# First expert's input assembled in PSUM from early slots and the last block's rows

## What was changed

The slots of expert 0 are read while the last dense block still runs, once the first two blocks are scattered (unfilled slots hold zeros), and split into high and low parts. TensorE brings them transposed into four PSUM banks by matmuls against the identity. The last block's rows, split likewise, are added to the same banks by matmuls against matrices `at_slot` (one for each tile, 128 rows by 384 slots), which have a one where a row's slot is and zeros elsewhere. The gate and token numbers of expert 0 come later, through a small read of their own. The filler matmuls go; the counts are loaded between the new matmuls. Expert 1 to 7 are fed as before. The diff, cut:

```diff
@@ Pool: the low parts of three of the last block's rows, ahead of its scatter
+                    for j in range(POOL_ROWS):
+                        row_low(pool, j, s_rowlo_pool)
+                    for j in range(SLT):
+                        pool.wait_ge(s_slot_in[j], 16)
@@ Sync: slots of expert 0 are read after the first two blocks' scatters
                 if e == 0:
-                    for b in range(NBLK):
+                    for b in range(NBLK - 1):
                         sp.wait_ge(s_scatter[b], 16 * TB)
+                elif e == 1:
+                    sp.wait_ge(s_slots_lo, SLT)
...
+            def load_first_tokens():
+                sp.wait_ge(s_scatter[NBLK - 1], 16 * TB)
+                for j in range(SLT):
+                    sp.dma_start(first_tokens[:, j, :], scratch[j * P:(j + 1) * P, DM:ROW]).then_inc(s_first_tokens, 16)
-            slots_after = {U0 + RING - 1: [0, 1]}
+            slots_after = {U0 + EARLY_SLOTS_AFTER: [0], U0 + RING - 1: [1]}
...
+                if u == U0 + RING - 1:
+                    load_first_tokens()
@@ ScalarE: high parts of the rows (after y_high of the last block) and of the early slots (last three dense steps)
+            def row_high(j):
+                act.wait_ge((s_rowa, s_rowd)[j % 2], 2 * (NBLK - 1) + j // 2 + 1)
+                act.wait_ge(*((s_Y, STEPS) if j else (s_H, STEPS)))
+                act.activation(rows_hi[j][:, :], rows[:, j, 0:DM], ACT.Copy).then_inc(s_rowhi, 1)
+            def slots_early_high(j):
+                act.wait_ge(s_slot_in[j], 16)
+                act.activation(slots_hi[:, j, :], slot_rows[:, j, 0:DM], ACT.Copy).then_inc(s_slots_hi, 1)
...
+                if i >= EARLY_SPLITS:
+                    slots_early_high(i - EARLY_SPLITS)
...
-            count = load_counts(act)
+            count = [load_count(act, n) for n in range(COUNTS_AHEAD)]
@@ DVE: matrices of ones at the slots, low parts, the counts (4 ahead of expert 0, 4 behind its hidden stage)
                     dve.tensor_copy(counts[:, :], r_bank[0][:, TB * E:TB * E + E]).then_inc(s_counts, 1)
+                    dve.wait_ge(s_numbers, 16)
+                    for j in range(TB):
+                        dve.tensor_scalar(at_slot[j][:, :], numbers[:, :], rank_of[:, j:j + 1], None, ALU.is_equal)\
+                           .then_inc(s_at_slot, 1)
+                    for j in range(POOL_ROWS, TB):
+                        row_low(dve, j, s_rowlo_dve)
...
+            def slots_early_low(j):
+                dve.wait_ge(s_slots_hi, j + 1)
+                dve.tensor_tensor(slots_lo[:, j, :], slot_rows[:, j, 0:DM], slots_hi[:, j, :].bitcast(F32),
+                                  ALU.subtract).then_inc(s_slots_lo, 1)
...
+                if e == 0:
+                    take_tokens(0)
+                    for n in range(COUNTS_AHEAD, E):
+                        count.append(load_count(dve, n))
...
-            count = load_counts(dve)
-            take_tokens(0)
+            count = [load_count(dve, n) for n in range(COUNTS_AHEAD)]
@@ TensorE
+            def early_slots(k):
+                pe.wait_ge(s_slots_lo, SLT)
+                pe.wait_ge(s_wide, 1)
+                pe.wait_ge(s_logitTc, NT)
+                dst, cols = bank[2 + k], slice(k * P, (k + 1) * P)
+                for j in range(SLT):
+                    own = slice(j * P, (j + 1) * P)
+                    if j == 0:
+                        pe.matmul(dst[:, 0:CAP], slots_hi[:, j, cols], wide[:, :], start=True, stop=False)
+                    else:
+                        pe.matmul(dst[:, own], slots_hi[:, j, cols], wide[:, 0:P], start=False, stop=False)
+                    pe.matmul(dst[:, own], slots_lo[:, j, cols], wide[:, 0:P], start=False, stop=False)
+            def late_rows(j, k):
+                pe.wait_ge(s_at_slot, j + 1)
+                pe.wait_ge(*((s_rowlo_pool, j + 1) if j < POOL_ROWS else (s_rowlo_dve, j - POOL_ROWS + 1)))
+                dst, cols, end = bank[2 + k][:, 0:CAP], slice(k * P, (k + 1) * P), j == TB - 1
+                pe.matmul(dst, rows_hi[j][:, cols], at_slot[j][:, :], start=False, stop=False)
+                last = pe.matmul(dst, rows_lo[j][:, cols], at_slot[j][:, :], start=False, stop=end)
+                if end:
+                    last.then_inc(s_eT, 1)
...
                     if b == NBLK - 1:
-                        keep_warm_routing(WARM_CHOICE)
+                        early_slots(0)
+                        early_slots(1)
                     ranks(b)
+                    if b == NBLK - 1:
+                        early_slots(2)
+                        early_slots(3)
...
-            count = load_counts(pe, lambda: keep_warm_routing(WARM_ROUTING))
+            count = []
+            pairs = [(j, k) for j in range(TB - 2) for k in range(KT)]
+            pairs += [(j, k) for k in range(KT) for j in (TB - 2, TB - 1)]
+            for n, (j, k) in enumerate(pairs):
+                late_rows(j, k)
+                if n % 2 and len(count) < E:
+                    count.append(load_count(pe, len(count)))
             announced = announce(0)
-            keep_warm_routing(WARM_EXPERTS)
-            for k in range(KT):
-                slot_transposes(0, k)
-                keep_warm_routing(WARM_SLOTS)
             go_on(0, announced, "first", (f"expert0_{WIDTHS[0]}", WIDTHS[0]))
```

More of the change, by code:

```diff
@@ L22, with build @@
 CHUNK, LEFT, RIGHT = 32, 16, 8
-def build(nc, dims, attn_in, mask_in, w_units, w_gate_in, const_in, out):
+def build(nc, dims, attn_in, mask_in, w_units, w_gate_in, const_in, numbers_in, out):
     B, H, S, D, M, E, CAP, DFF, EFF = dims
@@ L73, in build @@
     WARM_FIRST, WARM_SECOND = 40, 35
-    WARM_CHOICE, WARM_ROUTING, WARM_SLOTS = 10, 7, 2
-    WARM_EXPERTS = 24
+    EARLY_SLOTS_AFTER = 9
+    EARLY_SPLITS = STEPS - 3
+    POOL_ROWS = 3
+    COUNTS_AHEAD = 4
     HI_STEPS = (1, 2, 4)
@@ L174, in build @@
         assert slots_at + SLT * ROWP * 4 + 2 * DM * 4 <= XB[2]
+        numbers = at("numbers", [P, CAP], F32, slots_at + SLT * ROWP * 4 + DM * 4)
+        wide = at("wide", [P, CAP], F32R, slots_at + SLT * ROWP * 4 + 2 * DM * 4)
+        assert slots_at + SLT * ROWP * 4 + 2 * DM * 4 + CAP * 4 <= XB[2] and CAP <= DM
+        slots_hi = at("slots_hi", [P, SLT, DM], F32R, gx_at)
+        slots_lo = at("slots_lo", [P, SLT, DM], F32R, gx_at + SLT * DM * 4)
+        assert 2 * SLT * DM * 4 <= g_at - gx_at
+        rows_at = [XB[2] + E_SIZE] + [g_at + j * 2 * DM * 4 for j in range(TB - 1)]
+        assert E_SIZE + 2 * DM * 4 <= x_size[2] and (TB - 1) * 2 * DM * 4 <= misc_at - g_at
+        rows_hi = [at(f"rows_hi{j}", [P, DM], F32R, rows_at[j]) for j in range(TB)]
+        rows_lo = [at(f"rows_lo{j}", [P, DM], F32R, rows_at[j] + DM * 4) for j in range(TB)]
+        at_slot = [at(f"at_slot{j}", [P, CAP], F32R, yT_at + j * CAP * 4) for j in range(TB)]
+        assert TB * CAP * 4 <= 4 * KT * P * 4
         ident = misc("ident", [P, P])
@@ L206, in build @@
         e_token = misc("e_token", [P, E, SLT], I32)
+        first_tokens = misc("first_tokens", [P, SLT, 2])
         bank = [ctx.enter_context(nc.psum_tensor(f"bank{i}", [P, 512], F32)) for i in range(8)]
@@ L217, in build @@
         ey_bank = bank[2:5]
-        et_bank = lambda k: bank[6 + k % 2]
+        et_bank = lambda e, k: bank[6 + k % 2] if e else bank[2 + k]
         gx_sum = bank[6:8]
@@ L279, in build @@
         s_slot_in = [sem(f"s_slot_in{j}") for j in range(SLT)]
+        s_numbers = sem("s_numbers")
+        s_first_tokens = sem("s_first_tokens")
+        s_slots_hi = sem("s_slots_hi")
+        s_slots_lo = sem("s_slots_lo")
+        s_wide = sem("s_wide")
+        s_rowhi = sem("s_rowhi")
+        s_rowlo_pool = sem("s_rowlo_pool")
+        s_rowlo_dve = sem("s_rowlo_dve")
+        s_at_slot = sem("s_at_slot")
         s_eT = sem("s_eT")
@@ L323, in build, with row_low @@
         split_in_slot = {SPLIT_AFTER + u: u for u in range(EARLY)}
+        def row_low(engine, j, done):
+            engine.wait_ge(s_rowhi, j + 1)
+            for x0 in range(0, DM, DM // 2):
+                part = slice(x0, x0 + DM // 2)
+                last = engine.tensor_tensor(rows_lo[j][:, part], rows[:, j, part], rows_hi[j][:, part].bitcast(F32),
+                                            ALU.subtract)
+            last.then_inc(done, 1)
         split_in_step = {u - AHEAD: u for u in range(EARLY, U0)}
@@ L354, in build, with load_count @@
         tiles_of = lambda w: -(-w // P)
[L356 to L362, removed]
+        def load_count(engine, e):
+            if e == 0:
+                engine.wait_ge(s_counts, 1)
+            return engine.value_load(counts[0:1, e:e + 1], min_val=0, max_val=T)
         block = ctx.enter_context(nc.Block())
@@ L426, in _ @@
                 load_unit(u)
+                if u == U0 + RING - 1:
+                    load_first_tokens()
                 for e in slots_after.get(u, []):
                     load_slots(e)
```

(56 more changed lines are left out.)

## What the kernel has to compute

```python
x = attention(q, k, v, mem_k, mem_v)            # (1536, 512)
h = x @ w_in                                    # 512 -> 2048
x = (h / (1 + exp(-1.702 * h))) @ w_out         # 2048 -> 512
logits = x @ w_gate                             # 8 experts
expert_idx = argmax(logits); gate = softmax(logits)[expert_idx]
for i in range(N):                              # slots in token order
    e = expert_idx[i]
    if counts[e] < capacity:                    # 384
        disp[e, counts[e]] = x[i]; counts[e] += 1
h = maximum(disp[e] @ w1[e], 0); y = h @ w2[e]  # 512 -> 1024 -> 512
out[i] = gate[i] * y[expert_idx[i], slot[i]]    # zero if dropped
```

## Where the time went without the edit

| | us |
|---|---|
| median of three runs | 545.09 (544.92 to 545.4) |
| the profiled execution | 545.76, span 544.0 |
| TensorE busy | 517.7 (95%) |
| DVE busy | 278.4 (51%) |
| ScalarE busy | 223.0 (41%) |
| GpSimd busy | 183.0 (34%) |

### One profiled run, no edit

One profiled execution on the slowest core, in us unless ns is written; L12 is line 12 of the kernel. 1 busy time (PEld: TensorE's weight loads), 2 busy tenths in 40 slices (PEclk: granted clock), 3 DMA queues, 4 the chain that ended last, 5 costly groups with the idle time before them and its releaser, 6 DMA issues.

```text
span 544.0 us, 8989 instructions
## 1 busy us (share of the span) xinstructions
PE 517.7 (95%) x3420; PEld 435.4 (80%) x3420; DVE 278.4 (51%) x535; ACT 223.0 (41%) x374; POOL 183.0 (34%) x207
## 2 busy tenths in 40 slices
PE   7979999999999999999999999789999999899992
PEld 7868888888888778888878887778998878788881
DVE  4987674444233432234555546335445477757850
ACT  2554555443232122233434335024746266756620
POOL 4774442000000011000001200204667488989941
PEclk9899999999999999999999999899999999999997
DMA  8886241597000001002223423246856378766100
GB/s 280 250 264 197 98 139 76 182 312 204 1 0 2 0 11 68 1 0 77 78 78 101 171 78 117 79 131 204 329 198 206 110 304 277 267 240 214 42 25 32
DMA packets 25835, 74.01 MB, mean 136 GB/s; under 512 B 5039, under 2 KB 5039, under 8 KB 25776
## 3 DMA queue, kind: packets, MB, share of 16 engines
q1 hardware_dynamic: 21504, 66.58, 37.2%
q0 software_dynamic: 3840, 6.32, 3.2%
q10 hardware_dynamic: 432, 0.33, 0.2%
HBM read 60.58 MB, written 18.91 MB: 146 GB/s over the span
## 4 chain that ended last, share of the span: by engine, by line
PE 82%; DVE 5%; POOL 4%; issue 4%; DMA 3%; ACT 1%; SPq 0%; POOLq 0%; DVEq 0%; ACTq 0%
PE bank L1079 11%; PE bank L1081 10%; PE bank L1080 10%; PE bank L1125 8%; PE bank L1127 8%; PE bank L1126 8%; PE bank L1092 4%; PE bank L1306 3%; PE bank L1307 3%; PE bank L1308 3%; PE bank L1037 2%; PE bank L1071 2%; PE bank L1304 2%; PE bank L1094 2%; POOL w_lo L318 2%
## 5 line engine op out<-in xcount | busy, mean ns | idle before, releaser
L318 POOL TENSOR_TENSOR w_lo<-raw,w_hi 128x256 fp32r<-128x256 f32 x100 | 85.6, 893 | 43.3 <-ACT w_hi L302 43.3
L473 POOL DMA_INDIRECT dispatched_rows<-rows,slot_idx x12 | 11.9, 994 | 248.1 <-DVE slot_idx L864 133.6
L302 ACT ACTIVATE w_hi<-raw 128x1024 fp32r<-128x1024 f32 x80 | 82.8, 1052 | 3.2 <-DMA raw<-dense_units 3.1
L549 ACT ACTIVATE g<-bank 128x512 f32<-128x512 f32 x48 | 28.8, 600 | 134.0 <-PE bank L1081 134.0
L765 DVE SCALAR_TENSOR_TENSOR g<-g,bank 128x512 f32<-128x512 f32 x48 | 33.0, 687 | 97.4 <-ACT g L549 97.4
L1079 PE MATMUL bank<-x_hi,w_hi 128*128 128x512 f32 x192 | 77.5, 403 | 0.9 <-DVE x_lo L758 0.9
L1125 PE MATMUL bank<-w_hi,g_hi 128*128 128x512 f32 x192 | 77.0, 401 | 0.0
L1127 PE MATMUL bank<-w_hi,g_lo 128*128 128x512 f32 x192 | 75.9, 395 | 0.0
L1126 PE MATMUL bank<-w_lo,g_hi 128*128 128x512 f32 x192 | 75.8, 395 | 0.0
L1081 PE MATMUL bank<-x_hi,w_lo 128*128 128x512 f32 x192 | 75.6, 394 | 0.0
L1080 PE MATMUL bank<-x_lo,w_hi 128*128 128x512 f32 x192 | 75.5, 393 | 0.0
(11 more groups left out here) (118 smaller groups left out, 934.7 us busy)
## 6 DMA issues: line engine op xcount, KB each, us to landing
raw<-expert_units SPq DMA_DIRECT2D x64, 512.0 KB, 4.9
raw<-dense_units SPq DMA_DIRECT2D x16, 512.0 KB, 5.4
tile_in<-attention_tiles SPq DMA_DIRECT2D x12, 592.0 KB, 6.7
dispatched_rows<-empty SPq DMA_DIRECT2D x24, 257.0 KB, 12.3
slot_rows<-dispatched_rows SPq DMA_DIRECT2D x24, 257.0 KB, 3.8
tile_in<-attention_tiles SPq DMA_DIRECT2D x12, 384.0 KB, 3.9
out<-rows,e_token POOLq DMA_INDIRECT x24, 4.9
mask<-masks ACTq DMA_DIRECT2D x1, 288.0 KB, 4.8
```

The costliest lines, as they stand in the source:

```text
L302: act.activation(w_hi[u % RING][:, :], raw[u % RING][:, :], ACT.Copy).then_inc(s_whi, 1)
L318: last = engine.tensor_tensor(w_lo[u % RING][:, part], raw[u % RING][:, part], w_hi[u % RING][:, part].bitcast(F32), ALU.subtract)
```

## On the chip

Run time stayed within half a per cent, down by 0.47%.

| | before | after |
|---|---|---|
| median | 546.7 us (22 runs, 544.56 to 550.88) | 543.68 us (22 runs, 542.46 to 548.28) |
| ratio | | 0.9953, 95% interval 0.9934 to 0.9972 |
| profiled execution | 545.76 us, span 544.0 us | 543.69 us, span 542.0 us |

By the ratio the change gains 0.47%, 2.6 us of 546.7 us, where 8.4 us were forecast; the spans of the two profiled executions differ by 2.0 us. The first fence has the chain that ended last, by engine, from the page of the kernel before; the second has the span and the same line from the page of the kernel after. GpSimd and DMA, 4% and 3% of that chain before, are 1% and nothing now, so the trip through DRAM really is off it.

The account below looks back on a forecast made before the run. TensorE, almost without pause from expert 0's first matmul, was taken to set the end. That matmul: 346.0 + 6.2 + 0.9 + 1.1 + 0.7 = 354.9 us, 8.4 us earlier; predicted 536.7 us, range 534.6 to 539.6 us.

Parts of the forecast that it names:

- the forecast of 354.9 us: Start of expert 0's first matmul after the change, 8.4 us earlier than the 363.30 us before.
- TensorE sets the end, so the gain is how much earlier expert 0 starts.: From expert 0's first matmul on, TensorE works almost without a pause; starting it 8.4 us earlier gives the gain.
- The first comparison is ready near 346.0 us.: On DVE, after the slots are known at 345.2 us: first of four comparisons that replace the DRAM transfers.
- the bound of 0.57 us: On DVE: one comparison costs no more than a 384-column subtraction, 0.57 us.
- The late matmuls take 6.2 us, the counter loads 0.9 us more.: Before expert 0 on TensorE: 32 matmuls of 384 columns, 6.2 us with a short half-clock stretch; less-hidden counter loads add 0.9 us.
- A late matmul takes 0.15 us at full clock and 0.24 us at half.: On TensorE, 384 columns each, scaled from 256-column matmuls of 0.10 and 0.16 us; 32 take 4.8 or 7.7 us.
- 1.1 us for the last copy and subtraction.: Between the last late matmul and the start of expert 0: the last copy and subtraction take 1.1 us.
- 0.7 us to start the expert.: After the last copy and subtraction: starting expert 0 takes 0.7 us.
- The later stages shift as a whole.: From expert 0 on: early work fills idle engine time and weights are in place, so the 8.4 us should carry through.
- Strongest way to the other side: expert 1's rows land too late.: Expert 1's rows via DRAM land near 371 instead of 361 us; the 8.4 us are lost, end about 546.5 us.

## Afterwards

### Why the prediction was wrong

**The gain was expected to be 8.4 us; it was 2.6 us of 546.7 us (ratio 0.9953, 0.9934 to 0.9972).** The direction and the place were right, the size was not. The main cause is TensorE's own instruction stream. Among the 32 late matmuls, which add the last block's rows to expert 0's input, it reads the eight token counts by eight loads of 0.30 to 0.58 us, with a register operation of 0.15 us and waits around each, 1.05 us apiece: 8.4 us, from 347.3 to 355.7 us. Then it takes 3.0 us for the branches to expert 0. The kernel before read the same counts from 345.3 to 352.5 us, under the trip through DRAM, which lasted until 358.8 us. With the trip gone, the stream is the longest path.

With the eight loads made one on TensorE alone the kernel took 539.7 us (ratio to the kernel before 0.9882, 0.9809 to 0.9955), with those of DVE and ScalarE made one as well 538.95 us (0.9835, 0.9801 to 0.9869). Only the second ratio is clear of the one of the change alone. In the traces, the time from the end of the dense layer (the start of DVE's last row copy) to the last instruction was 6.6 and 6.3 us shorter than before the change, against 2.5 us with the change alone.

In the traces expert 0 starts at 358.8 us, 3.9 us later than the forecast of 354.9 us: 1.3 us are a later start of the late matmuls, 1.4 us their length, 1.1 us the branches behind them. Another 3.1 us are lost within expert 0, and 0.7 us won ahead of expert 5 without a known reason. That leaves 2.1 of the 8.4 us; the spans differ by 2.0 us.

Step by step:

- *TensorE sets the end, so the gain is how much earlier expert 0 starts.* The path was right as far as transfers go: the chain after has none. But the path ran through TensorE's instruction stream, which the sum held to be nearly free.
- *The first comparison is ready near 346.0 us.* It was 347.1 us, and the first late matmul started at 347.3 us, when those of the early slots were through. A comparison takes 0.41 us, less than the bound of 0.57 us. But 0.4 us had been lost near 50 us, long before any changed instruction (scatter between executions, as far as these traces tell), and 1.1 us were lost in the choice of the experts: GpSimd's new subtractions (339.94 to 344.11 us) slow down DVE's operations beside them, three of which took 0.61, 0.44 and 0.65 us instead of 0.19 us. With the subtractions on DVE, all took 0.19 us. The prediction saw those engines idle and did not ask which operations run beside them. The three slow ones read two operands in SBUF; the reduction between them, with one operand, stayed at 0.19 us. The Trainium skill, page "SBUF — State Buffer", section "Who interferes with whom", states that a DVE instruction with two SBUF inputs contends with a GpSimd instruction that reads SBUF. By that rule just these would slow down, and the trace agrees.
- *The late matmuls take 6.2 us, the counter loads 0.9 us more.* This is the term that failed first. They took 8.55 us together, not 7.1 us, and the loads set it: in a run with all low parts computed on DVE the clock was full throughout and they took 8.8 us, where 32 matmuls of 0.18 us would make 5.8 us. With a single load they took 7.2 us, about 3.0 us of it at half clock. The prediction knew the 1.0 us of a first load and added 0.9 us for all eight, while two matmuls of 0.17 us can't hide a second, third and eighth one. The Trainium skill, page "DMA: Bandwidth & Descriptors", section "Latency and other measured facts", gives about 600 ns as the floor of a load into a register. The trace differs, with loads down to 0.296 us, and the measurement decides; it is the whole group of 1.05 us that counts.
- *A late matmul takes 0.15 us at full clock and 0.24 us at half.* It took 0.17 and 0.32 us. The prediction divided a stretch of 1 us by the number of filler matmuls in it, but such a count holds every matmul that touches the stretch. The timeline before gives 2.98 us for 14 of them from 346.26 us on, nearly all at half clock, 0.21 us each and not 0.16 us. That the single-load run came near the forecast 7.1 us is luck: the dearer matmuls took up what the loads gave back.

```profile
...
346.26 2.98 PE L1200 MATMUL bank<-w_hi 128*128 128x256 f32 x14 [2.29 <-DVE counts L866]
...
```

- *1.1 us for the last copy and subtraction.* It was 1.1 us.
- *0.7 us to start the expert.* It was 1.8 us, since the branches stand behind the eighth load. With the single load the start followed 0.1 us behind the subtraction.
- *The later stages shift as a whole.* This failed as well, and cost 3.1 us of the 4.9 us by which expert 0 started sooner behind the dense layer. One half is the clock: TensorE's array stands still for 2.9 us during the branches, and 1.2 us later the granted clock is at half, 1.2 GHz instead of 2.4 GHz, for 3.4 us (360.0 to 363.4 us). Expert 0's hidden stage, its first product, took 8.96 us instead of 7.41 us. With three filler matmuls in the pause, and every load kept, it took 7.42 us and the kernel 542.6 us (ratio 0.9938, 0.9914 to 0.9962). The other half are counter loads on DVE and ScalarE, four on each, which the change moved behind expert 0's hidden stage. There they hold up DVE's work for expert 1 by 2.4 us and ScalarE's by 2.0 us: the output stage, the second product, took 8.64 us instead of 7.06 us, and 7.05 us with one load on each. Which of the two engines sets it was not separated.
- *Strongest way to the other side: expert 1's rows land too late.* This did not happen. Their reads were issued from 357.4 to 359.9 us and no read of slots in this kernel took longer than 4.9 us to land, while TensorE's transposes of them began at 369.9 us and then waited for DVE, not for a transfer.

Even with one load on every engine the time from the end of the dense layer to expert 1's first matmul is 6.7 us shorter than before, not 8.4 us, and GpSimd's subtractions still cost 1.1 us of it. What stays open is why the first stretch at half clock, which starts between 344.8 and 347.0 us, lasts 3.4 us in four of the traces, 6.8 us in two and is missing in one, and the 0.7 us that appear ahead of expert 5.

### What to carry to other kernels

Before a long wait is taken away, list what every engine's instruction stream does under its cover (register loads, branches, assertions), and price it as a path of its own: busy times and the chain of the old kernel don't show it. Loads of several registers can be one instruction. Where filler matmuls go, look whether a pause of TensorE's array opens ahead of the next stage; here filling it kept the clock full. And take the time of one matmul from its starts in a timeline, not from counts by stretch.

### What the runs showed of the hardware that was not expected

- One load of eight counts into eight registers takes 0.78 us in TensorE's stream; eight loads of one take 0.30 to 0.58 us each, 8.4 us with what stands around them.
- A pause of 2.9 us in TensorE's array was followed by half clock for 3.4 us, beginning 1.2 us after the array was busy again in the changed kernel (358.8, then 360.0 us) and 0.4 us after it with the low parts on DVE (357.6, then 358.0 us). With pauses of 1.2 us at the same place, in three kernels (354.6 to 355.85 us in one), the clock stayed full. The pause alone does not tell it: the first half clock of the changed kernel, from 346.3 us on, came behind a pause of 1.4 us (343.5 to 344.9 us) among small matmuls.
- DVE operations of 128x32 elements with two operands in SBUF took 0.44 to 0.65 us instead of 0.19 us beside GpSimd's 128x256 subtractions; the reduction with one operand between them took 0.19 us as before.
